# Attention output turned to tokens by VectorE and device memory in place of TensorE

**Profiler page.** One profiled execution on the slowest core, in us unless ns is written; L12 is line 12 of the kernel. 1 busy time (PEld: TensorE's weight loads), 2 busy tenths in 40 slices (PEclk: granted clock), 3 DMA queues, 4 the chain that ended last, 5 costly groups with the idle time before them and its releaser, 6 DMA issues.

```text
span 453.8 us, 8752 instructions
## 1 busy us (share of the span) xinstructions
PE 440.0 (97%) x3067; PEld 335.4 (74%) x3067; DVE 343.0 (76%) x717; ACT 355.4 (78%) x654; POOL 163.2 (36%) x244
## 2 busy tenths in 40 slices
PE   8899999999999999999999999889999999999996
PEld 7778777887777878777887434355788888888885
DVE  2767777867867877777766576389999899979991
ACT  6687887987979879788775155198999999989961
POOL 3252461633625434255001010034455455535530
PEclk9999999999999999999999999989999999999999
DMA  8216529256284371752964999930000200020002
GB/s 308 78 36 201 209 52 346 54 145 251 45 290 131 88 308 36 246 178 49 400 243 187 382 417 419 420 125 0 0 3 1 94 0 2 0 93 1 0 2 92
DMA packets 23803, 67.32 MB, mean 148 GB/s; under 512 B 2768, under 2 KB 11856, under 8 KB 18640
## 3 DMA queue, kind: packets, MB, share of 16 engines
q1 hardware_dynamic: 23472, 66.60, 41.0%
q10 hardware_dynamic: 288, 0.16, 0.1%
HBM read 58.10 MB, written 3.15 MB: 135 GB/s over the span
## 4 chain that ended last, share of the span: by engine, by line
PE 90%; DMA 4%; DVE 3%; ACT 1%; issue 1%; SPq 0%; POOL 0%; DVEq 0%; ACTq 0%; POOLq 0%
PE b L1064 15%; PE b L1046 14%; PE b L1265 10%; PE b L1266 10%; PE b L1267 10%; PE b L1032 10%; PE b L1033 7%; DMA ring_b<-in_w 4%; PE b L1183 3%; PE b L1252 2%; PE b L1078 2%; PE b L1015 2%; PE b L1089 2%; PE b L1083 1%; PE b L1291 1%
## 5 line engine op out<-in xcount | busy, mean ns | idle before, releaser
L513 ACT ACTIVATE probs<-b,st 128x768 f32<-128x768 f32 x96 | 94.7, 987 | 23.3 <-DVE st L789 21.9
L478 POOL TENSOR_TENSOR uu<-uu,sq 128x256 f32<-128x256 f32 x94 | 69.2, 757 | 105.0 <-ACT uu L630 105.0
L786 DVE TENSOR_REDUCE st<-b 128x1 f32<-128x768 f32 x96 | 91.3, 951 | 11.9 <-PE b L1033 11.9
L1046 PE MATMUL b<-const,probs 128*128 128x128 f32 x576 | 83.1, 274 | 1.6 <-ACT pt L524 1.6
L1265 PE MATMUL b<-woh,gh 128*128 128x512 f32 x192 | 75.7, 394 | 0.0
L1266 PE MATMUL b<-wol,gh 128*128 128x512 f32 x192 | 75.4, 393 | 0.0
L1032 PE MATMUL b<-kt,qt 96*128 96x384 f32 x192 | 74.5, 388 | 0.5 <-ACT probs L513 0.5
L1046 PEld LDWEIGHTS b<-const,probs 128*128 128x128 f32 x576 | 66.2, 140 | 10.5 <-issue 6.1
L798 DVE COPY pt<-b 128x256 f32<-128x256 f32 x96 | 40.5, 422 | 41.8 <-PE b L1046 25.6
L524 ACT ACTIVATE pt<-b 128x512 f32<-128x512 f32 x96 | 57.2, 596 | 16.9 <-PE b L1064 9.2
L1033 PE MATMUL b<-kt,qt 128*128 128x384 f32 x192 | 65.0, 339 | 0.0
(11 more groups left out here) (132 smaller groups left out, 737.7 us busy)
## 6 DMA issues: line engine op xcount, KB each, us to landing
ring<-in_w SPq DMA_DIRECT2D x16, 1024.0 KB, 9.6
ring_b<-in_w SPq DMA_DIRECT2D x9, 1024.0 KB, 8.3
raw<-in_k SPq DMA_DIRECT2D x16, 384.0 KB, 3.7
raw<-in_q SPq DMA_DIRECT2D x16, 384.0 KB, 4.2
ring_n<-in_w SPq DMA_DIRECT2D x4, 1024.0 KB, 11.6
wo_raw<-in_w_out SPq DMA_DIRECT2D x4, 1024.0 KB, 11.3
win<-in_w_in SPq DMA_DIRECT2D x4, 1024.0 KB, 12.3
ring_x<-in_w SPq DMA_DIRECT2D x3, 1024.0 KB, 9.6
```

The costliest lines, as they stand in the source:

```text
L478: ins = pool.tensor_tensor(uu[:, r, cols], uu[:, r, cols], sq[:, r, cols], ALU.mult)
L513: act.activation(probs[:, h].rearrange("p (a n) -> p a n", a=2), score[h][:, :].rearrange("p (a n) -> p a n", a=2)[:, :, 0:HALF], ACT.Exp, ...
L786: dve.tensor_reduce(neg, score[h][:, :].rearrange("p (a n) -> p a n", a=2)[:, :, 0:HALF], AX.XY, ALU.max, negate=True).then_inc(max_done, 1)
L1046: ins = pe.transpose(turned(u)[:, t * P:(t + 1) * P], probs[:, h, t * P:(t + 1) * P], ident[:, :])
```

**Old kernel.**

| What | Value |
|---|---|
| Median of 3 | 454.74 us (453.58 to 454.8) |
| Profiled execution, its own time | 455.62 us |
| Its span | 453.8 us |
| TensorE (PE) busy | 440.0 us, 97% |
| VectorE (DVE) busy | 343.0 us, 76% |
| ScalarE (ACT) busy | 355.4 us, 78% |
| GpSimd (POOL) busy | 163.2 us, 36% |
| Mean granted clock of TensorE | 0.995 |
| Chain that ended last | TensorE 90%, DMA 4%, VectorE 3% |

**Computes.**

```python
scores = where(q_bucket == k_bucket, scale * q @ k.T, -1e9)
attn = exp(scores - rowmax); attn /= attn.sum(-1) + 1e-9
x = (attn @ v).transpose(0, 2, 1, 3).reshape(1536, 512)   # q, k, v: (2, 8, 768, 64)
logits = x @ phi                                          # phi: (512, 32)
d = softmax(logits, over tokens); c = softmax(logits, over slots)
slot_input = d.T @ x                                      # (32, 512)
slot_out = relu(slot_input @ w1) @ w2                     # each expert has 4 slots
y = c @ slot_out
out = (h - tanh(h)) @ w_out   # h = y @ w_in
```

**Change tried.** For all pairs but the last (`BOUNCED = 7`), TensorE makes the logits of a block alone. VectorE transposes `xt` in blocks of 32 x 32 into `turned_quads`, one buffer, which lies in the part of `x` that belongs to the last pair. SyncE then moves the pair to a tensor in device memory (`spread`, four transfers) and back to its place in `x` (one transfer), where GpSimd scales it with `rv`. The columns of `x` are now ordered by quarter, tile and column. The last pair goes by TensorE as before. The diff, without the new semaphores and the new argument:

```diff
 HELD = 4
 NPAIR = TILES
+QUADS = P // 32
+BOUNCED = PAIRS - 1
 UNIT_ALL = UNITS * PAIRS
 OUT_ALL = TILES * PAIRS
...
     region_x = at[0]
     x = sb("x", [P, PAIRS * TILES * P])
+    turned_quads = x[:, BOUNCED * TILES * P:]
     region_lg = at[0] + 4 * TOK * SLOTS
     logits = sb("logits", [P, 2 * TOK, SLOTS])
...
             return b01 if u == UNIT_ALL - 2 else ptp
 
+        def x_of(pair):
+
+            return x[:, pair * TILES * P:(pair + 1) * TILES * P]
+
+        def by_quads(ap):
+
+            return ap.rearrange("p (i t a) -> p i t a", i=QUADS, a=32)
+
         def tile_back(n):
 
...
                         sp.wait_ge(qa_copied[h], 16)
                     load_raw(0, h, pair)
+
+            def spread_quads(pair):
+
+                sp.wait_ge(x_stored, 3 * pair + 3)
+                for i in range(QUADS):
+                    sp.dma_start(spread[pair].rearrange("j b i n -> i b j n")[i],
+                                 turned_quads[32 * i:32 * i + 32, :].rearrange("b (j n) -> b j n", j=QUADS)).then_inc(quads_out, 16)
+
+            def fetch_quads(pair):
+
+                sp.wait_ge(quads_out, 64 * pair + 64)
+                sp.dma_start(x_of(pair), spread[pair].rearrange("j b i n -> (j b) (i n)")).then_inc(x_landed, 16)
 
             for h in range(2):
...
                 if p + 1 < PAIRS:
                     next_raw(p + 1)
+                if p >= 2:
+                    spread_quads(p - 2)
                 for n in range(2 * (p - 1), min(2 * p, OWN)):
                     load_half(n)
+                if p >= 2:
+                    fetch_quads(p - 2)
                 if p + 1 < PAIRS:
                     sp.wait_ge(pv_done, 3 * p)
...
             sp.wait_ge(pv_done, 3 * (PAIRS - 1))
             load_half(OWN)
+            spread_quads(BOUNCED - 1)
+            fetch_quads(BOUNCED - 1)
             sp.wait_ge(s_ready, UNITS * (PAIRS - 1) + 2 * HELD)
             load_half(OWN + 1)
...
                     pool.tensor_tensor(into, lg[:, g % 2, 0], lg[:, g % 2, 1], ALU.add).then_inc(lg_joined, 1)
 
+            def scale_x(pair):
+
+                pool.wait_ge(x_landed, 16 * (pair + 1))
+                pool.wait_ge(rinv_done, 3 * pair + 3)
+                r0 = pair * TILES % 12
+                for h in range(2):
+                    held = by_quads(x_of(pair))[:, 2 * h:2 * h + 2]
+                    share = rv[:, r0:r0 + TILES, h].unsqueeze(1).unsqueeze(3).to_broadcast([P, 2, TILES, 32])
+                    pool.tensor_tensor(held, held, share, ALU.mult).then_inc(x_scaled, 1)
+
             pool.memset(x[:, 0:P], 0.0).then_inc(x_zeroed, 1)
             low_k(0, 0)
...
                         add_logits(3 * p - 4)
                 add_logits(3 * p - 3)
+                if p > 1:
+                    scale_x(p - 2)
                 add_logits(3 * p - 2)
-            for g in range(SINGLE - 3, SINGLE):
-                add_logits(g)
+            add_logits(SINGLE - 3)
+            add_logits(SINGLE - 2)
+            scale_x(BOUNCED - 1)
+            add_logits(SINGLE - 1)
 
             pool.wait_ge(l1_done, 1)
...
                 first = tiles[0] % XT
                 act.wait_ge(pv_done, g + 1)
+                if 2 <= g < SINGLE:
+                    act.wait_ge(x_stored, g - 1)
                 act.activation(xt[:, first:first + len(tiles)], by_tiles(ox[:, 0:len(tiles) * P]), ACT.Copy).then_inc(ot_copied, 1)
 
...
                 into, count = 16 + 2 * (tiles[0] % 2), 2 * len(tiles)
                 dve.wait_ge(den_done, g + 1)
+                if tiles[0] >= 12:
+                    dve.wait_ge(x_scaled, 2 * (tiles[0] // TILES - 1))
                 dve.reciprocal(rv[:, tiles[0] % 12:tiles[0] % 12 + len(tiles), :].rearrange("p t h -> p (t h)"),
                                st[:, into:into + count]).then_inc(rinv_done, 1)
...
 
             def keep_tiles(g):
+
                 tiles = BLOCKS[g]
-                count = 2 * len(tiles)
-                src = mb[:, 0:2 * P] if g < SINGLE else tile_back(tiles[0])
-                dve.tensor_tensor(x[:, tiles[0] * P:(tiles[-1] + 1) * P].rearrange("p (r d) -> p r d", d=D),
-                                  src.rearrange("p (r d) -> p r d", d=D),
-                                  rv[:, tiles[0] % 12:tiles[0] % 12 + len(tiles), :].rearrange("p t h -> p (t h)").unsqueeze(2)
-                                  .to_broadcast([P, count, D]), ALU.mult).then_inc(x_stored, 1)
+                p, t0 = divmod(tiles[0], TILES)
+                if p < BOUNCED:
+                    if p and t0 == 0:
+                        dve.wait_ge(quads_out, 64 * p)
+                    first = tiles[0] % XT
+                    dve.transpose(turned_quads.rearrange("p (j t a) -> p t j a", j=QUADS, a=32)[:, t0:t0 + len(tiles)],
+                                  xt[:, first:first + len(tiles)].rearrange("p t (j b) -> p t j b", j=QUADS)).then_inc(x_stored, 1)
+                    return
+                dve.wait_ge(quads_out, 64 * p)
+                for n in tiles:
+                    share = rv[:, n % 12, :].unsqueeze(2).unsqueeze(3).to_broadcast([P, 2, 2, 32])
+                    ins = dve.tensor_tensor(by_quads(x_of(p))[:, :, n % TILES, :].rearrange("p (h e) a -> p h e a", h=2),
+                                            tile_back(n).rearrange("p (h e a) -> p h e a", h=2, e=2), share, ALU.mult)
+                ins.then_inc(x_stored, 1)
 
             def row_max(u):
...
                     ins = pe.matmul(turned_logits(n), xt[:, n % XT], phi8[:, p, :, :].rearrange("p h s -> p (h s)"),
                                     start=True, stop=True)
+                if p < BOUNCED:
+                    ins.then_inc(x_written, 1)
+                    return
                 if g == len(BLOCKS) - 1:
                     ins.then_inc(lg_made, 1)
...
             keep_warm(6)
 
+            pe.wait_ge(x_scaled, 2 * BOUNCED)
             for r in range(TOK // 4):
                 if r < 2:
...
                     tt = 4 * r + g
                     b, t = divmod(tt, TILES)
-                    xs = x[:, b * KT * S:(b + 1) * KT * S].rearrange("p (k n) -> p k n", k=KT)[:, :, t * P:(t + 1) * P]
+                    xs = x[:, b * KT * S:(b + 1) * KT * S].rearrange("p (k t a) -> p k t a", t=TILES, a=32)[:, :, t, :]
                     ins = pe.matmul(b23[32 * g:32 * g + 32, 0:512], dd[:, tt, :], xs,
                                     start=(r == 0), stop=(r == TOK // 4 - 1))
```

More of the change, by code:

```diff
@@ L62, with bucket_attention_soft_moe_tanh_ffn @@
 C3, C5 = -1.0 / 3.0, 2.0 / 15.0
-def bucket_attention_soft_moe_tanh_ffn(nc, q, k, v, proj, phi, w1, w2, w_in, w_out, consts, out):
+def bucket_attention_soft_moe_tanh_ffn(nc, q, k, v, proj, phi, w1, w2, w_in, w_out, consts, spread, out):
     base = DMA_ROOM + 128
@@ L217, in bucket_attention_soft_moe_tanh_ffn @@
             sem("x_written"), sem("x_stored"))
+        quads_out, x_landed, x_scaled = sem("quads_out"), sem("x_landed"), sem("x_scaled")
         lg_made, lg_stored, lg_joined = sem("logits_made"), sem("logits_stored"), sem("logits_joined")
@@ L1372 @@
         args.append(nc.dram_tensor(f"in_{name}", a.shape, mybir.dt.from_np(a.dtype), kind="ExternalInput").ap())
+    spread = nc.dram_tensor("spread", (BOUNCED, QUADS, 32, QUADS, TILES * 32), F32).ap()
     out = nc.dram_tensor("out_tiles", (CHUNKS, P, 4, 512), F32, kind="ExternalOutput").ap()
-    bucket_attention_soft_moe_tanh_ffn(nc, *args, out)
+    bucket_attention_soft_moe_tanh_ffn(nc, *args, spread, out)
     r = run_bass_kernel_spmd(nc, [arrays], core_ids=[0])
```

**Estimate beforehand.** TensorE was taken to set the pace in attention. Its loss of 44.5 us through VectorE's six waits, less 4.8 us of transposes saved, made 40 us more: 494 us, between 476 and 508.

**Effect.** The kernel now needs 13.7% more time.

The changed kernel takes 516.6 us (median of 4 executions, 514.36 to 520.0) against 454.77 us before, a ratio of 1.137 with a 95% interval of 1.1308 to 1.1431. It is 61.8 us slower.

A forecast was written before the change was run, and what follows sets the result against it.

The forecast's parts named there:

- GpSimd's scaling: On GpSimd in the attention loop: the added scaling of turned pairs fits into idle time, with no cost counted.
- The direction and the mechanism: At the first block of pairs 1 to 6, VectorE waits for the shared buffer; slower by over 0.3%, chance 0.91.
- The length of the wait: At the first block of a pair, VectorE stands still for some 8.5 us until the shared buffer is emptied.
- the landing of the transfers out: After the last of four issues out of the shared buffer, landing takes another 2.9 us or so, to about 163.
- The issue of the four transfers: On SyncE behind the raw loads: four issues at 0.64 us each take 2.6 us, to 160.1.
- The way from VectorE's asking to the last raw load: From VectorE at a pair's first block, 154.31, to the last raw load issued on SyncE, 157.53: 3.2 us.
- The clock: TensorE's granted clock after each wait: the prediction has no term for it and adds nothing.
- VectorE's loss: Passed on to TensorE in attention: 7.8 us for each of pairs 1 to 5, 5.5 for pair 6, 44.5 in all.
- The saving of 4.8 us: On TensorE in attention: 21 of 24 blocks lose two transposes, 0.23 us a block, 4.8 us off the time.

**Why the prediction was wrong.**

The prediction was 494 us, 40 us more than before; measured are 516.6 us, 61.8 us more. The cause of the outcome is shown. VectorE waits six times for the one shared buffer of turned blocks, 59.7 us in all, since SyncE issues the transfers that empty it late in its order: behind the masks of the second head and four raw loads. With the buffer kept and the transfers alone issued a turn earlier, no such wait was left and the kernel took 470.23 us. With the blocks turned in place and GpSimd's scaling moved out of the way of its other work, and all operations and transfers kept, it took 454.49 us against 454.83 before. So the work and traffic of the change, less what TensorE saves, cost nothing that can be measured; what costs the 62 us is that VectorE and GpSimd wait for the transfers where the change has them wait.

- **The direction and the mechanism were right.** The prediction said that VectorE would stand still at the first block of pairs 1 to 6, five times long and once shorter. The measured waits are 11.2, 10.6, 10.9, 9.9 and 11.5 us, and 5.7 us for pair 6.
- **The length of the wait was too short: 8.5 us, where it is 10.8 us in the mean of the five long ones. The step that failed is the landing of the transfers out.** It was put at 2.9 us from the end of the last issue, by another transfer of 192 KB, with the raw loads ahead of it named but not charged. So counted it measured 4.8 us (mean of the five; 5.2 us from the start of an issue). With the transfers issued ahead of the raw loads the landing was 2.0 us, the six waits came to 31.3 us, and the kernel took 487.44 us. The prediction took the raw loads to land after 4.2 us, a median over all of them. The trace of before had the one that counts: the last of the four takes 5.9 us and lands at 163.0, just when the prediction had the transfers behind it landed. Two smaller terms nearly cancel. The issue of the four transfers took 2.1 us and not 2.6. The way from VectorE's asking to the last raw load was 3.9 us and not 3.2, since the first two transfers of masks took 2.05 to 2.23 us to issue in four of the five turns, against 1.26 us before; in the turn where they took 1.26 us the wait was the shortest, 9.9 us. Why they take longer is not settled.
- **The clock was left out of the sum.** This term stood at nothing, without a reason. After a wait in which TensorE stood without work for 9.3 us it came out at a granted clock of 0.50. With its idle time filled by work that nobody reads, and the waits the same (59.0 us), the kernel took 507.63 us instead of 516.6: 9.0 us.
- **VectorE's loss was passed on to TensorE nearly whole, as forecast.** The six turns are 65.2 us longer. By an estimate these are 59.7 us of waits and 9 us of clock, less some 3.6 us, since VectorE had about 0.6 us of idle time before the next copy in any case (6 x 0.6). The prediction had 44.5 us for them.
- **The saving of 4.8 us was too large.** The prediction took all that TensorE no longer does, 0.23 us a block, off the time. The turns without a wait are 1.4 us shorter altogether, and in the kernel without either wait the three turns of a pair about 0.2 us, where 3 x 0.23 = 0.7 us was counted. TensorE's work got shorter, but the next scores wait for ScalarE's exponentials. In the kernel before the transposes of one unit start at 150.15 and the scores behind them at 150.90, 0.75 us on; in the changed kernel that is 144.71 and 145.69, 0.98 us on. The weight load of these scores shows the wait, first before, then after:

```profile
150.89 0.19 PEld L1032 LDWEIGHTS b<-kt,qt 96*128 96x128 f32 x1 [0.17 <-ACT probs L513]
```

```profile
144.71 0.82 PE L1103 MATMUL b<-const,probs 128*128 128x128 f32 x6
145.69 0.19 PEld L1089 LDWEIGHTS b<-kt,qt 96*128 96x128 f32 x1 [0.40 <-ACT probs L557]
145.69 0.44 PE L1089 MATMUL b<-kt,qt 96*128 96x384 f32 x1 [0.16 <-ACT probs L557]
```

  In this turn the 0.23 us that TensorE saved went into the wait for the exponential. Being busy 97% of the span did not make TensorE's every operation a part of the time.
- **GpSimd's scaling was said to fit into idle time.** Its 11.5 us of work do, its place did not. Without the shared buffer but with the scaling where the change puts it, the kernel took 479.83 us: GpSimd waits 88.1 us for transfers back, and its low parts, the masks and the staging of bits come late. With the scaling moved as well it took 454.49 us. In the changed kernel the wait for the buffer covers this nearly or wholly: moving the scaling alone gave 513.94 us instead of 516.6, with executions that overlap.
- **The range** ended at 508 us. The loss of the six turns was put at 44.5 us and measured 65.2, the saving at 4.8 and measured 1.4: 24 us between them. Of these the longer waits make some 11.6 us, the clock 9 and the saving 3.4. The measured median lies 22.6 us above the predicted 494 us, and the profiled execution, from which the turns are taken, took 520.0 us.

**What to carry to other kernels.**

When a buffer is emptied by a transfer, look up where that transfer stands in the order of the engine that issues it. Here the wait for the buffer lasted until what stood ahead had been waited for, issued and nearly landed; issuing just ahead of the raw loads brought 29.2 us, and issuing one turn earlier 46.4 us. Take the landing from the last transfer of the burst ahead, not from a median over all. An engine with idle time can take new work, but not a new wait: put the work where its input has landed long since. Add to a forecast stall the time for which TensorE runs at half clock behind it, and take a saving on the busiest engine only where no other engine ends its wait.

**What the runs showed that was not expected.**

Two chains of waits in one loop do not add up: the second cost some 2.7 us or less beneath the first and 25.3 us without it. A transfer of 96 KB took 2.0 us to land ahead of four raw loads and 5.2 us behind them. One of 384 KB took 5.9 us where it was issued some 3 us after 2 MB of weight loads, and 10 us where it was issued right behind them (in the kernel with the transfers out moved ahead of the raw loads). A stop of 9.3 us brought TensorE's clock to the lower level. With 7.4 us of the wait filled the clock stayed up where the idle rest was 0.9 to 1.7 us, and fell where it was 3.8 us.
